# First block's loads, banks and bias reordered, and the last output tile in two halves, in an attention, experts and SoLU kernel

**Profiler page.** The page is one execution under the profiler, slowest core; times in us unless marked ns, Lnnn a source line. Parts: engine busy times, 40 slices in busy tenths (PEclk is TensorE's granted clock), DMA queues, the critical chain, the costliest instruction groups (busy, mean ns, idle before and its releaser), DMA issues.

```text
span 745.5 us, 12507 instructions
## 1 busy us (share of the span) xinstructions
PE 740.5 (99%) x3972; PEld 650.6 (87%) x3972; DVE 514.9 (69%) x1031; ACT 224.2 (30%) x421; POOL 348.5 (47%) x335
## 2 busy tenths in 40 slices
PE   9999999999999999999999999999999999999998
PEld 8888899889898998988988898989898887888886
DVE  5777777676666766767666676676669858767772
ACT  5767741111111111111111111111115475433322
POOL 5358446153542535425263352643519986442400
PEclk9999999999999999999999999999999999999999
DMA  9735300100101000011000100000030200000001
GB/s 258 204 106 148 106 30 1 57 29 29 39 18 56 28 28 28 28 56 28 28 28 28 56 26 31 28 28 0 0 114 18 96 0 15 15 29 28 20 25 42
DMA packets 38082, 36.11 MB, mean 48 GB/s; under 512 B 14496, under 2 KB 30880, under 8 KB 38048
## 3 DMA queue, kind: packets, MB, share of 16 engines
q1 hardware_dynamic: 36448, 33.59, 14.8%
q10 hardware_dynamic: 1600, 2.10, 0.8%
HBM read 32.54 MB, written 3.15 MB: 48 GB/s over the span
## 4 chain that ended last, share of the span: by engine, by line
PE 96%; DVE 2%; ACT 1%; issue 1%; POOL 0%; DVEq 0%; POOLq 0%
PE y_ps L864 35%; PE p_ps L844 31%; PE o_ps L911 5%; PE s_ps L882 3%; PE pT_ps L892 3%; PE up_ps L1090 3%; PE up_ps L1089 3%; PE up_ps L1091 3%; PE out_ps L1119 2%; PE out_ps L1121 2%; PE out_ps L1120 2%; PE lnT_ps L1104 1%; PE xt_ps L922 1%; PE xr_ps L1013 1%; PE o_ps L989 1%
## 5 line engine op out<-in xcount | busy, mean ns | idle before, releaser
L864 PE MATMUL y_ps<-w2s,hs 128*128 128x512 f32 x1140 | 286.0, 395 | 0.1
L844 PE MATMUL p_ps<-xs,ws 128*128 128x384 f32 x1344 | 255.1, 336 | 0.0
L864 PEld LDWEIGHTS y_ps<-w2s,hs 128*128 128x128 f32 x1140 | 212.3, 188 | 41.0 <-DVE acc L1565 0.7
L844 PEld LDWEIGHTS p_ps<-xs,ws 128*128 128x128 f32 x1344 | 237.5, 188 | 11.0
L1565 DVE SCALAR_TENSOR_TENSOR acc<-y_ps,pr,acc 128x512 f32<-128x512 f32 x178 | 133.0, 748 | 79.8 <-PE y_ps L864 79.0
L1183 ACT ACTIVATE hs<-hs_sum 128x384 fp32r<-128x384 f32 x128 | 67.3, 526 | 352.4 <-DVE hs_sum L1530 233.4
L1549 DVE SCALAR_TENSOR_TENSOR hs<-hs_sum,hs 128x384 fp32r<-128x384 f32 x128 | 97.0, 767 | 4.3 <-ACT hs L1183 2.3
L625 POOL TENSOR_TENSOR ws_sum<-raw_sum 128x256 f32<-128x256 f32 x16 | 11.8, 737 | 146.3 <-PE p_ps L844 146.0
L656 POOL CAST w2s<-raw_sum 128x1024 fp32r<-128x1024 f32 x16 | 16.9, 1055 | 86.3 <-PE y_ps L864 86.3
L1196 ACT ACTIVATE neg_s<-neg_s,row 128x256 f32<-128x256 f32 (+1 forms) x96 | 42.0, 482 | 24.2 <-DVE row L1584 24.1
L1584 DVE CUSTOM_DVE_ANT_0 neg_s<-s_ps,bias 128x256 f32<-128x256 f32 (+1 forms) x92 | 32.9, 398 | 18.4 <-PE s_ps L882 16.4
(11 more groups left out here) (163 smaller groups left out, 965.8 us busy)
## 6 DMA issues: line engine op xcount, KB each, us to landing
raw_sum<-in_w SPq DMA_DIRECT2D x28, 512.0 KB, 3.5
qk<-in_qkW SPq DMA_DIRECT2D x32, 128.0 KB, 3.7
qk<-in_qkW SPq DMA_DIRECT2D x16, 256.0 KB, 3.7
v_sb<-in_v SPq DMA_DIRECT2D x16, 192.0 KB, 3.1
out<-o_sb SPq DMA_DIRECT2D x12, 256.0 KB, 2.0
raw_sum<-in_w ACTq DMA_DIRECT2D x4, 512.0 KB, 7.6
raw_sum<-in_w_in SPq DMA_DIRECT2D x1, 2048.0 KB, 7.8
wout_lo_a_sum<-in_w_out SPq DMA_DIRECT2D x1, 1792.0 KB, 7.6
```

What stands on the lines that cost most here:

```text
L844: mm = nc.tensor.matmul(bank, ws[slot][:, w, part, kk, :], xs[:, 2 * bt + kk, x, part, :], start=(kk == 0 and w == 1 and x == 1), stop=(kk ...
L864: mm = nc.tensor.matmul(mixed_at(s, t), hs[ring][:, h, b, tok], w2s[slot][:, w, f, :], start=(f == 0 and h == 1 and w == 1), stop=(f == 1 ...
```

**Old kernel.**

| | before |
|---|---|
| median of 3 runs | 747.38 us (747.08 to 747.5) |
| the profiled execution: time, span of the profile | 747.51 us, 745.5 us |
| TensorE matmul busy | 740.5 us (99%) |
| TensorE weight load busy | 650.6 us (87%) |
| VectorE busy | 514.9 us (69%) |
| GpSimd busy | 348.5 us (47%) |
| ScalarE busy | 224.2 us (30%) |
| granted TensorE clock | 1.0 over the span |
| chain that ended last | PE 96%, DVE 2%, ACT 1%, issue 1% |

**Task.**

```python
# attention: batch 2, 8 heads, 768 positions, head size 64, n_global 8, n_local 96
scores = scale * (q @ k.T) + bias            # bias = -slope[h] * distance
scores = where(keep, scores, -1e9)           # keep: first 8 keys, or the 96 last ones
x = softmax(scores) @ v                      # -> (1536, 512)
# experts: E = 4, D = 512, F = 1024
out += p[:, e:e+1] * (maximum(x @ w1[e], 0) @ w2[e])
# SoLU layer
h = x @ w_in                                 # 512 -> 1024
solu = h * softmax(h)
ln = (solu - mean(solu)) / sqrt(var(solu) + 1e-6) * g_ln
return ln @ w_out                            # (1536, 512)
```

**Change tried.**

- SyncE issues only the query half of block 0's load; ScalarE's queue issues the own-keys half, once GpSimd's first memset is done. All later loads of SyncE come one issue earlier.
- TensorE's idle matmuls go from ten to nine. The four filler transposes of block 1 write another bank.
- Block 0's four score tiles go to four banks (two of them `o_ps`), and VectorE waits for the one score that it reads, instead of for three (four for the second head).
- ScalarE makes the second bias ahead of the branch.
- The down product of the last tile is made as two passes of 24 matmuls of 256 columns, in two banks; each half is copied and stored by itself.
- In the tail's second pair, VectorE takes the second tile's moments ahead of the first tile's `ln_lo`, and its `affine` ahead of one accumulation.

```diff
-WARM_UP = 10
+WARM_UP = 9
+        def last_out(part):
+            return xr_ps[:, 0:DM // 2] if part else out_ps[1][:, 0:DM // 2]
-        def score_bank(j, b, m):
+        def score_bank(j, b, m, e):
+            if isinstance(j, int) and j == 0 and b == 0 and e:
+                return o_ps[:, m, :]
             if isinstance(j, int) and j == 0 and b == 1:
                 return xt_ps[:, 512 * m:512 * m + 512]
             return s_ps[m][:, :]
...
-            for b in range(BL):
+            sp.dma_start(qk[0][:, 0:2 * P], qkW[0:2].rearrange("a d s -> (a d) s")[:, 0:2 * P]).then_inc(qk_loaded[0], 16)
+            for b in range(1, BL):
                 load_qk(b // STEPS_PAIR, b)
...
-            for s in range(TT):
+            for s in range(TT - 1):
                 sp.wait_ge(out_copied, s + 1)
                 sp.dma_start(out[s * P:(s + 1) * P, :], o_sb[:, s % 2, :]).then_inc(out_stored[s % 2], 16)
...
+            for part in range(2):
+                cols = slice(part * DM // 2, (part + 1) * DM // 2)
+                sp.wait_ge(out_copied, TT + part)
+                sp.dma_start(out[(TT - 1) * P:, cols], o_sb[:, 1, cols]).then_inc(out_stored[1], 16)
...
-                    nc.tensor.transpose(o_ps[:, 1, 0:P], ident[:, :], ident[:, :])
+                    nc.tensor.transpose(pT_ps[1][:, 0:P], ident[:, :], ident[:, :])
...
+            def last_down(part):
+                s = TT - 1
+                if part == 0:
+                    pe.wait_ge(ln_split, s + 1)
+                    at_least(pe, out_copied, s - 1)
+                cols = slice(part * DM // 2, (part + 1) * DM // 2)
+                for c in range(FC):
+                    nc.tensor.matmul(last_out(part), ln_hi[1][:, c, :], wout_hi(c)[:, cols], start=(c == 0), stop=False)
+                    nc.tensor.matmul(last_out(part), ln_hi[1][:, c, :], wout_lo(c)[:, cols], start=False, stop=False)
+                    mm = nc.tensor.matmul(last_out(part), ln_lo[1][:, c, :], wout_hi(c)[:, cols], start=False,
+                                          stop=(c == FC - 1))
+                mm.then_inc(out_ready, 1)
...
-            down(TT - 1, 0, 1)
+            last_down(0)
+            last_down(1)
...
+            act.wait_ge(idle_ready, 1)
+            act.dma_start(qk[0][:, 4 * P:], qkW[0:2].rearrange("a d s -> (a d) s")[:, (QB + W) * P:(QB + W + 2) * P]
+                          ).then_inc(qk_loaded[0], 16)
             act.wait_ge(pool_step, 2)
             nc.scalar.activation(counts[:, 8:9], minus_half[:, :], ACT.Exp).then_inc(exp_loaded, 1)
+            second_bias()
             with act.If(is_short(act)):
-                second_bias()
                 attend()
...
-            copy_out(TT - 1)
+            act.wait_ge(out_stored[1], 16 * (DUOS - 1))
+            for part in range(2):
+                act.wait_ge(out_ready, TT + part)
+                nc.scalar.activation(o_sb[:, 1, part * DM // 2:(part + 1) * DM // 2], last_out(part), ACT.Copy
+                                     ).then_inc(out_copied, 1)
...
-                dve.wait_ge(scored, START + UL * j + 4 * b + 3 + m)
+                first = isinstance(j, int) and j == 0 and b == 0
+                dve.wait_ge(scored, START + 1 + 2 * e + m if first else START + UL * j + 4 * b + 3 + m)
...
                 left_moments(1)
+                moments(1)
                 ln_lo_part(0)
-                moments(1)
+                affine(1)
                 add_up(LAST, 4, 1, E - 1)
-                affine(1)
                 fourth_up(1)
```

More of the change, by code:

```diff
@@ L565, in _ @@
             sp.dma_start(wout_raw_b[:, :], rows[:, FC - 1:]).then_inc(wout_loaded, 16)
-            for s in range(TT):
+            for s in range(TT - 1):
                 sp.wait_ge(out_copied, s + 1)
                 sp.dma_start(out[s * P:(s + 1) * P, :], o_sb[:, s % 2, :]).then_inc(out_stored[s % 2], 16)
-            for m in range(2):
-                sp.wait_ge(out_stored[m], 16 * DUOS)
+            for part in range(2):
+                cols = slice(part * DM // 2, (part + 1) * DM // 2)
+                sp.wait_ge(out_copied, TT + part)
+                sp.dma_start(out[(TT - 1) * P:, cols], o_sb[:, 1, cols]).then_inc(out_stored[1], 16)
+            sp.wait_ge(out_stored[0], 16 * DUOS)
+            sp.wait_ge(out_stored[1], 16 * DUOS + 16)
         @block.gpsimd
@@ L881, in scores @@
                         keys = qk[b][rows, :].rearrange("p (n c) -> p n c", c=P)[:, 2 + e:5 + e:2, :]
-                    nc.tensor.matmul(score_bank(j, b, m)[:, 2 * e * P + (0 if i else P):2 * (e + 1) * P],
+                    nc.tensor.matmul(score_bank(j, b, m, e)[:, 2 * e * P + (0 if i else P):2 * (e + 1) * P],
                                      qk[b][rows, e * P:(e + 1) * P], keys, start=True, stop=True).then_inc(scored, 1)
@@ L1579, in add_bias @@
                 if i:
-                    s, c, o = score_bank(j, b, m)[:, at:at + 2 * P], c[:, 0:2 * P], neg_s[:, t % (2 * STEP_TILES), :]
+                    s, c, o = score_bank(j, b, m, e)[:, at:at + 2 * P], c[:, 0:2 * P], neg_s[:, t % (2 * STEP_TILES), :]
                 else:
-                    s, c, o = score_bank(j, b, m)[:, at + P:at + 2 * P], c[:, 2 * P:], neg_s[:, t % (2 * STEP_TILES), P:]
+                    s, c, o = score_bank(j, b, m, e)[:, at + P:at + 2 * P], c[:, 2 * P:], neg_s[:, t % (2 * STEP_TILES), P:]
                 dve.sem_inc(waited, 1)
```

**Effect.** Change in run time: -0.21%.

| | before | after |
|---|---|---|
| median of 18 runs | 747.35 us (746.92 to 747.87) | 745.75 us (745.49 to 746.40) |
| ratio after / before | | 0.9979, 95% interval 0.9973 to 0.9985 |
| the profiled execution: time, span | 747.51 us, 745.5 us | 746.24 us, 744.3 us |

The change saves 1.6 us, 0.21%. Note that the profiled execution of after, at 746.24 us, is 0.5 us above the median of its kernel; the experiments show why.

A forecast was written before the change was run, and what follows sets the result against it. The prediction took TensorE to bound the kernel nearly everywhere; -0.65 us at the start, -0.45 us in the last stage and +0.1 us at the end made -1.0 us, from 747.38 to 746.4 us, range 745.6 to 747.2 us.

The forecast's parts named there:

- within 0.2%: Whole kernel: forecast class "same", chance 0.72; faster (under 745.9 us) had 0.25, slower 0.03.
- The bound: Whole kernel: TensorE, busy 740.5 of 745.5 us, sets the time; only waits at both ends and in the last stage give.
- The wait in the tail: Last stage: TensorE's 0.41 us wait before its transposes goes, 0.45 us with the pipeline's drain.
- the second normalisation: Last stage: the second tile's moments, moved into VectorE's 1.12 us idle, reach it about 1.5 us earlier.
- The end: Last output tile: halved matmuls +0.5 us, last copy -0.22 us, last store about -0.2 us; net +0.1 us.
- The smaller copy: Kernel's end: the last copy halves from 0.60 us, -0.22 us.
- The smaller last store: Kernel's end: the last store is half as large, about -0.2 us.
- The start: Kernel's start: first exponentials about 0.8 us sooner, of which TensorE gets perhaps 0.65 us and the attention keeps it.
- the warm-up: Start: nine matmuls of 0.46 us instead of ten start the first scores 0.46 us sooner, if both loads landed by 5.15 us.
- the banks: Start: the first bias addition waits 1.40 us for three scores; with four banks it waits for one.
- The prediction's path: Start: earlier scores, bias additions and second bias bring the first exponentials about 0.8 us sooner; TensorE gets perhaps 0.65 us.
- The counter-case: Both ends: clock or loads hold the first scores, halved matmuls stay at 0.14 us, +0.9 us at the end: 748.0 us.

**Why the prediction was right, and where its terms were off.**

The kernel went from 747.35 to 745.75 us, 1.60 us or 0.21% less (interval 0.15% to 0.27%). The prediction was 746.4 us, range 745.6 to 747.2, "within 0.2%" with 0.72. The range held the time, near its lower edge. The median lies just beyond the 0.2%, and the interval lies on both sides of that line, so which of the two classes it was stays undecided. The direction and all three places were right, and the saving was 1.6 us where 1.0 was forecast.

The main cause of the outcome: TensorE is busy for 99% of the span, and the change takes out waits of its chain at the start and in the last stage, and shortens the copy and store behind its last matmul. Nothing later takes this back. Run alone against the kernel before, VectorE's new order in the tail gave 0.74 us, the last tile in halves 0.49 us and the new start 0.53 us; the last two intervals (0.9984 to 1.0002) still include zero. The traces put 0.57 us in the tail's second pair, 0.4 us at the end, and 0.2 to 0.8 us at the start, by when TensorE's clock rose in each execution.

- **The bound.** The prediction said that only waits at the two ends and one in the last stage could give. Right: TensorE's busy time is 740.5 us in both profiles, and the span fell from 745.5 to 744.3 us.
- **The wait in the tail, predicted -0.45 us.** Right in mechanism, a little small. VectorE idled 1.12 us for ScalarE's high part; the second tile's moments now fill it and delay nothing. From the start of TensorE's last matmul ahead of the second tile's transposes to those transposes it was 0.80 us (625.77 to 626.57) and is 0.23 us (625.61 to 625.84): 0.57 us. The prediction had the second normalisation 1.5 us earlier; it came 2.1 us earlier (623.15 against 625.27 us), of which 0.16 us is the lead from the start, and the transposes needed only part of it. With this reordering alone the kernel took 746.74 us against 747.48.
- **The end, predicted +0.1 us net, measured -0.4 us.** This is the term that was mis-sized. The prediction halved the last tile's 24 matmuls of 512 columns into 48 of 256 and took +0.5 us for it, from a row of eight 256-column score passes in 1.13 us, "0.13 to 0.14 us each". By that price 48 of them are 6.2 to 6.7 us, and not the "5.5 to 6.4" of its sum. The price is itself a misreading. The eight passes of that row start between 9.36 and 10.11 us, 0.108 us apart; dividing 1.13 by eight spreads over them the last pass's own 0.38 us, which the next work overlaps. In the last tile the halved matmuls start 0.118 us apart ((741.41 - 735.84) / 47) and the whole ones started 0.232 us apart, so the whole stretch to the last copy went from 5.78 to 5.88 us only: +0.10 us in place of +0.5. The smaller copy (0.60 to 0.38 us, -0.22) was as said. The smaller last store gave -0.3 us, not -0.2: with the halves kept but one store of 256 KB the kernel took 746.13 us against 745.85, and the time from the last copy to the end of the span was 2.4 us instead of 2.15. The Trainium skill ("TensorE: Matmul & The Clock Gate", section "Wait — 56ns, not 53.3ns?") gives columns / 2.4 GHz plus about 2.5 ns from one matmul to the next at the upper clock, an estimate of 109 ns at 256 columns and 216 ns at 512; the traces have 118 and 232 ns, a little more at both sizes and nearly in proportion to the columns, as that page has it.
- **The start, predicted -0.65 us.** The size is near the -0.53 us of the start's changes alone (746.95 us against 747.48), in part by luck, since two of its reasons, the warm-up and the banks, do not show.
  - The prediction let the first scores start 0.46 us sooner by cutting one warm-up matmul. They did start 0.42 us sooner, but nothing shows of it: with ten warm-up matmuls the changed kernel took 745.90 us, and block 2's scores started at 8.58 us with ten as with nine. Where TensorE's clock rises early, the engine stands before block 1's scores until its load is in, at 5.9 to 6.0 us. Where it rises late, block 0's scores that now come sooner run at the lower clock and take 1.58 us in place of 1.23.
  - The prediction gave four banks for block 0's scores, so that an addition need not wait for three of them, a part of it. Nothing shows of that either: with two banks again the kernel took 745.72 us. With an early rise the addition waits for its own bias, which hangs on the load of the counts; with a late rise the two banks were not measured.
  - The prediction's path ran over block 0's first additions and the exponentials to TensorE's transposes. That was the chain in the trace of before (clock record from 6.26 us), though the second bias, ready at 6.9 us, was not on it. In after's first trace (6.93 us) the chain is TensorE's own. With an early rise it runs through block 1's load, which the prediction does not name; it asked only for block 0's two loads. With the old start TensorE got into block 1's scores at 6.50 us and into block 2's at 9.18, with the new one at 5.90 and 8.59: 0.6 us. With SyncE issuing all of block 0's load again the kernel took 746.12 us, with the second bias behind the branch again 746.03 us. Either is a few tenths above 745.75, below what the intervals can separate, so the shares of the load and the bias in the median stay open.
- **The counter-case, 748.0 us**, rested on the clock or the loads keeping the first scores where they are and on matmuls that stay at 0.14 us. Its own terms do not reach it: 747.38 + 0.9 - 0.42 is 747.9 us, and 747.4 us with the 0.45 us of the tail. A late rise happens, in the very execution of after that was profiled, and leaves 0.2 us of the start's gain there; halved matmuls at 0.14 us did not happen.

The granted clock column prints 1.00 for all of the start, in the trace of after as in the others, but the records under it begin only at 6.93 us in after's first trace and at 4.12 us in its second. Before that the 1.2 GHz level shows in the durations of the passes: 631 ns for a 256-column pass at 5.7 to 6.2 us in the first, 377 ns at 5.0 to 5.2 us in the second. The Trainium skill ("TensorE: Matmul & The Clock Gate", section "Part 1: The HAM clock gate") says that the number of matmuls at the lower clock at a kernel's start varies from run to run; these traces agree, and a start that is read from one profile has to be read with that in mind.

**What to carry to other kernels.**

On an engine that is busy throughout, a few tenths of a microsecond are found where its chain has a wait: look for an engine idle just ahead of it and move independent work of the next tile into that gap. To price a pipelined instruction, take the step from one start to the next, and not a row's duration over its count. At the very end of a kernel, halve the last tile: the halved matmuls cost 0.1 us more, and the last copy and store, which nothing hides, give back 0.5 us. At the very start, a load issued early can delay the others: here one more load from a second queue put the counts 0.3 to 0.4 us later. Before adding one, see which small load the first computation hangs on.

**What the runs showed of the hardware that was not expected.**

- The rise of TensorE's clock at the start came at different points in executions of one kernel, and 0.5 us of its time goes with it: 745.70 us with 377 ns passes at 5.0 us (clock record from 4.12 us), 746.24 us with 631 ns passes at 5.7 us (record from 6.93 us). The profile's clock column reads 1.00 in both.
- A load of 2 KB issued first, at 0.74 us in every trace, reached its reader at 3.36 to 3.47 us with one queue issuing behind it (four traces), at 3.67 to 3.75 us with one load more from ScalarE's queue at 0.97 us (eight traces), and at 4.16 us with two (two traces).
- The last store landed 0.25 to 0.3 us sooner with 128 KB than with 256 KB, of about 2.2 and 2.5 us. The Trainium skill ("DMA: Bandwidth & Descriptors", section "Anatomy of one DMA — SWDGE (gpsimd) path") gives, for another path of issue, a fixed part of about 2.0 us and a part by size of bytes / 436 GB/s; as an estimate that is 0.3 us for the 128 KB saved, and the traces agree.
